# Attention features kept as float32, and split into halves later in wide pieces

### Which function is being tuned?

```python
f = 1.0 / (1.0 + np.exp(-f_logit))
for t in range(S):
    state = f[:, :, t, :, None] * state + np.einsum('bhd,bhe->bhde', k[:, :, t], v[:, :, t])
    y[:, :, t] = np.einsum('bhd,bhde->bhe', q[:, :, t], state)
...
h = x @ w_in                                    # 384 -> 2048
g = h * np.tanh(np.log1p(np.exp(h)))
x = g @ w_out                                   # 2048 -> 384
...
gate = 1.0 / (1.0 + np.exp(-(x @ w_gate)))      # 384 -> 1536
out = (gate * (x @ w_val)) @ w_out2             # 1536 -> 384
```

### Which lines change?

Attention copies the transposed features to `xraw`, plain float32, in the memory of `xlo`. The halves are made later, for one feature group of 128 rows and one tile of 512 tokens at a time: ScalarE writes `xhi`, and VectorE writes `xlo` over `xraw`. The six pieces of pass 0 are made in the drain step (B, 0); the six of each later pass during the pass before it, at units 8, 11, 14, 17, 20 and 23. The hidden matmuls wait for the pieces of their tile. The `redo` branch is changed in the same way and left out here.

```diff
+SPLIT_AT = [8 + 3 * k for k in range(TP * KC)]
...
+        at = [top[0]]
         xlo = sb("xlo", [P, KC, N_TOK], F32R)
+        xraw = sb("xraw", [P, KC, N_TOK], F32, at)
...
 # ScalarE
-            def x_high(b, n):
+            def x_rows(b, n):
                 g = b * NCH + n
                 act.wait_ge(yt_done, g + 1)
-                act.activation(xhi[:, :, bass.ds(g * C, C)], yt_ps, ACT.Copy).then_inc(xhi_done, 1)
+                act.activation(xraw[:, :, bass.ds(g * C, C)], yt_ps, ACT.Copy).then_inc(rows_done, 1)
+            def split_high(p, k, m=units):
+                if m is units:
+                    act.wait_ge(rows_done, (k // KC + 1) * (TILE // C) if isinstance(p, int) else B * NCH)
+                c, cols = k % KC, bass.ds(p * PASS + k // KC * TILE, TILE)
+                act.activation(xhi[:, c, cols], xraw[:, c, cols], ACT.Copy).then_inc(m.split_hi_done, 1)
...
-                for lag, do in ((0, gates), (1, q_halves), (3, y_rows), (4, x_high), (0, keep_total), (2, widen), (1, k_rows)):
+                for lag, do in ((0, gates), (1, q_halves), (3, y_rows), (4, x_rows), (0, keep_total), (2, widen), (1, k_rows)):
+                    if do is widen and isinstance(b, int) and (b, n) == (B, 0):
+                        for k in range(KC):
+                            split_high(0, k)
                     if at := lag_a(b, n, lag):
                         do(*at)
+                if isinstance(b, int) and (b, n) == (B, 0):
+                    for k in range(KC, TP * KC):
+                        split_high(0, k)
...
+                if i in SPLIT_AT and not isinstance(p, int):
+                    split_high(p + 1, SPLIT_AT.index(i))
...
 # VectorE
-            def x_low(b, n):
-                g = b * NCH + n
-                dve.wait_ge(xhi_done, g + 1)
-                cols = bass.ds(g * C, C)
-                dve.tensor_tensor(xlo[:, :, cols], yt_ps, xhi[:, :, cols].bitcast(F32), ALU.subtract).then_inc(xlo_done, 1)
+            def split_low(p, k, m=units):
+                c, cols = k % KC, bass.ds(p * PASS + k // KC * TILE, TILE)
+                dve.wait_ge(m.split_hi_done, p * (TP * KC) + k + 1)
+                dve.tensor_tensor(xlo[:, c, cols], xraw[:, c, cols], xhi[:, c, cols].bitcast(F32),
+                                  ALU.subtract).then_inc(m.split_done, 1)
...
-                for lag, do in ((0, suffixes), (0, k_decayed), (2, decay), (4, x_low), (0, prefixes), (0, q_decayed), (1, mask)):
+                for lag, do in ((0, suffixes), (0, k_decayed), (2, decay), (0, prefixes), (0, q_decayed), (1, mask)):
+                    if do is mask and isinstance(b, int) and (b, n) == (B, 0):
+                        for k in range(KC):
+                            split_low(0, k)
                     if at := lag_a(b, n, lag):
                         do(*at)
+                if isinstance(b, int) and (b, n) == (B, 0):
+                    for k in range(KC, TP * KC):
+                        split_low(0, k)
...
+                if i in SPLIT_AT and not isinstance(p, int):
+                    split_low(p + 1, SPLIT_AT.index(i))
...
 # TensorE, hidden
+                if j == 0:
+                    pe.wait_ge(m.split_done, p * (TP * KC) + (t + 1) * KC)
...
 # TensorE, features
-                wait(pe, xlo_done, g)
+                wait(pe, rows_done, g)
```

More of the change, by code:

```diff
@@ L197, in attention_mlp_mlp @@
         decay_done, wide_done = sem("decay_done"), sem("wide_done")
-        yt_done, xhi_done, xlo_done = sem("yt_done"), sem("xhi_done"), sem("xlo_done")
+        yt_done, rows_done = sem("yt_done"), sem("rows_done")
         col_min_done, guard_t_done, min_done, guard_done = sem("col_min_done"), sem("guard_t_done"), sem("min_done"), sem("guard_done")
@@ L203, in attention_mlp_mlp @@
         scan_done, carried, zq_done, sums_done = sem("scan_done"), sem("carried"), sem("zq_done"), sem("sums_done")
-        redo_y, redo_yt, redo_hi = sem("redo_y"), sem("redo_yt"), sem("redo_hi")
+        redo_y, redo_yt = sem("redo_y"), sem("redo_yt")
         raw_in = [sem(f"raw_in{i}") for i in range(STAGES)]
         w_hi_done, w_ready = sem("w_hi_done"), sem("w_ready")
-        Unit = namedtuple("Unit", "h_done tanh_done silu_done angle_done square_done shifted_done cubic_done g_done ghi_done g_ready")
+        Unit = namedtuple("Unit", "h_done tanh_done silu_done angle_done square_done shifted_done cubic_done g_done ghi_done g_ready split_hi_done split_done")
         units, again = (Unit(*(sem(which + name) for name in Unit._fields)) for which in ("", "again_"))
@@ L539, in redo_chunks @@
                     act.wait_ge(redo_yt, g + 1)
-                    act.activation(xhi[:, :, bass.ds(g * C, C)], yt_ps, ACT.Copy).then_inc(redo_hi, 1)
+                    act.activation(xraw[:, :, bass.ds(g * C, C)], yt_ps, ACT.Copy).then_inc(redo_free, 1)
             def again_units():
+                for k in range(TP * KC):
+                    split_high(0, k, again)
                 first_unit(again)
@@ L747, in again_units @@
             def again_units():
+                for k in range(TP * KC):
+                    split_low(0, k, again)
                 for do in (silu, cubic, finish, low):
@@ L783, in redo_scans @@
                         dve.wait_ge(carried, s + 1)
-                    dve.wait_ge(redo_hi, g + 1)
-                    cols = bass.ds(g * C, C)
-                    dve.tensor_tensor(xlo[:, :, cols], yt_ps, xhi[:, :, cols].bitcast(F32), ALU.subtract).then_inc(redo_free, 1)
             redo(dve, redo_tokens, redo_scans, again_units)
-            dve.wait_ge(xlo_done, B * NCH)
+            dve.wait_ge(rows_done, B * NCH)
             dve.memset(consts[:, 11:12], 0.0).then_inc(attention_over, 1)
@@ L955, in _ @@
             redo(pe, lambda: None, redo_sums, again_units)
-            pe.wait_ge(xlo_done, B * NCH)
+            pe.wait_ge(rows_done, B * NCH)
             def project(p, i):
```

### Where does the old version spend its time?

One profiled execution on the slowest core, in us unless ns is written; L12 is line 12 of the kernel. 1 busy time (PEld: TensorE's weight loads), 2 busy tenths in 40 slices (PEclk: granted clock), 3 DMA queues, 4 the chain that ended last, 5 costly groups with the idle time before them and its releaser, 6 DMA issues.

```text
span 1017.7 us, 14097 instructions
## 1 busy us (share of the span) xinstructions
PE 992.5 (98%) x4917; PEld 818.7 (80%) x4917; DVE 532.0 (52%) x750; ACT 512.0 (50%) x865; POOL 135.9 (13%) x150
## 2 busy tenths in 40 slices
PE   5999999999999999999999999999999999999998
PEld 4988888788878888778888788888888888888886
DVE  7999986766666666587777422222222222222221
ACT  4666666877787777787777311121311122212212
POOL 3233234100000000034444500000000000000000
PEclk9999999999999999999999999999999999999999
DMA  6666641000000000001111100000100000100001
GB/s 221 190 203 186 197 144 40 24 1 1 1 0 0 0 0 0 0 24 49 53 48 47 39 1 1 1 0 1 63 0 0 0 0 24 38 1 1 1 1 62
DMA packets 36491, 42.25 MB, mean 42 GB/s; under 512 B 2913, under 2 KB 24929, under 8 KB 36449
## 3 DMA queue, kind: packets, MB, share of 16 engines
q1 hardware_dynamic: 36448, 41.69, 13.2%
HBM read 36.96 MB, written 4.72 MB: 41 GB/s over the span
## 4 chain that ended last, share of the span: by engine, by line
PE 90%; DVE 5%; issue 2%; ACT 2%; DMA 0%; DVEq 0%; ACTq 0%
PE banks L843 28%; PE banks L845 27%; PE banks L844 27%; PE banks L867 2%; PE banks L882 2%; DVE suffix L663 1%; PE banks L887 1%; DVE prefix L680 1%; PE banks L899 1%; DVE xlo L713 1%; PE banks L909 1%; PE banks L872 1%; PE banks L894 0%; DVE probs L697 0%; ACT qt L495 0%
## 5 line engine op out<-in xcount | busy, mean ns | idle before, releaser
L843 PE MATMUL banks<-xhi,whi 128*128 (+1 forms) x720 | 284.5, 395 | 0.0
L845 PE MATMUL banks<-xhi,wlo 128*128 (+1 forms) x720 | 283.0, 393 | 0.0
L844 PE MATMUL banks<-xlo,whi 128*128 (+1 forms) x720 | 280.5, 390 | 0.0
L843 PE MATMUL banks<-ghi,whi 128*128 128x512 f32 x504 | 199.8, 396 | 5.4 <-DVE glo L653 5.0
L811 DVE TENSOR_TENSOR prod<-prod,banks 128x512 f32<-128x512 f32 x72 | 49.5, 687 | 290.2 <-PE banks L845 290.2
L845 PE MATMUL banks<-ghi,wlo 128*128 128x512 f32 x504 | 197.8, 392 | 0.0
L844 PE MATMUL banks<-glo,whi 128*128 128x512 f32 x504 | 196.4, 390 | 0.0
L845 PEld LDWEIGHTS banks<-xhi,wlo 128*128 128x128 f32 x720 | 135.1, 188 | 32.2
L844 PEld LDWEIGHTS banks<-xlo,whi 128*128 128x128 f32 x720 | 135.3, 188 | 30.8
L843 PEld LDWEIGHTS banks<-xhi,whi 128*128 128x128 f32 x720 | 135.1, 188 | 28.6
L567 ACT ACTIVATE prod<-banks 128x512 f32<-128x512 f32 x72 | 43.2, 600 | 187.6 <-PE banks L845 187.6
(11 more groups left out here) (71 smaller groups left out, 949.3 us busy)
## 6 DMA issues: line engine op xcount, KB each, us to landing
xb<-f_dram SPq DMA_DIRECT2D x24, 256.0 KB, 3.3
kb<-k_dram SPq DMA_DIRECT2D x24, 256.0 KB, 3.3
qb<-q_dram SPq DMA_DIRECT2D x24, 256.0 KB, 3.6
raw<-w_out_dram SPq DMA_DIRECT2D x28, 192.0 KB, 2.4
vb<-v_dram SPq DMA_DIRECT2D x24, 192.0 KB, 2.4
out_dram<-rows_out SPq DMA_DIRECT2D x15, 256.0 KB, 2.2
raw<-w_in_dram SPq DMA_DIRECT2D x16, 192.0 KB, 2.6
raw<-w_gate_dram SPq DMA_DIRECT2D x12, 192.0 KB, 2.5
```

Source lines behind the costliest of these rows:

```text
L843: pe.matmul(ps, hi, xh, start=first, stop=False)
L844: pe.matmul(ps, hi, xl, start=False, stop=False)
L845: return pe.matmul(ps, lo, xh, start=False, stop=last)
```

### What were the times without the change?

| | before |
|---|---|
| median of 3 runs | 1021.92 us (1021.41 to 1023.66) |
| the profiled execution: its own time, and its span | 1019.9 us, 1017.7 us |
| TensorE busy | 992.5 us (98%) |
| VectorE busy | 532.0 us (52%) |
| ScalarE busy | 512.0 us (50%) |
| GpSimd busy | 135.9 us (13%) |
| granted TensorE clock | 1.00 throughout |
| chain of waits, TensorE | 90% |
| chain of waits, VectorE | 5% |

### Did it help?

| | before | after |
|---|---|---|
| median of the timed runs (6 and 6) | 1022.12 us (1021.41 to 1025.08) | 1017.60 us (1017.23 to 1018.10) |
| the profiled execution: its own time, and its span | 1019.9 us, 1017.7 us | 1017.37 us, 1015.0 us |
| TensorE busy | 992.5 us | 992.6 us |
| VectorE busy | 532.0 us | 534.0 us |
| ScalarE busy | 512.0 us | 520.7 us |

The account below looks back on a forecast made before the run. The prediction took TensorE as the floor in attention, nearly tied with VectorE, with only its idle time to win. It summed 1021.9 - 3.4 (attention) + 0.1 (feed-forward pairs) = 1018.6 us, range 1016.4 to 1021.3 us.

Parts of the forecast that it names:

- TensorE as the floor in attention: Attention: TensorE, nearly tied with VectorE, bounds the time; only its idle time, 0.14 and 0.80 us in two windows, can be won.
- VectorE was said to fall: Attention: removing a 0.55 us subtraction from each of 24 chunks takes VectorE from about 19.6 to near 17.8 us per 20 us.
- TensorE idles 0.47 us per 20 us, so 3.1 us, and a little more: Attention: most of TensorE's 3.1 us idle time over 130 us comes back, plus a little: gain about 3.4 us.
- little more: Attention: busy matmuls also hide part of a wait, so a little is added, making the gain about 3.4 us.
- the transposes now wait for ScalarE's copy alone: Attention: TensorE's transposes no longer wait for the subtraction behind ScalarE's copy; no separate size was given.
- The three pairs: Drain: the first three of six pairs put about 2.1 us ahead of the last mask; 5.3 us of slack take it.
- The twelve pairs of the first feed-forward: First feed-forward, one pair per three units: they fit in ScalarE's and VectorE's idle time and cost about 0.1 us.
- The route to a slower kernel: First feed-forward: each of twelve pairs delays an activation's low half 0.70 us, 8.4 us in all, ending near 1026.9; slower: 0.06.

### Why was the prediction right?

The main cause of the 4.5 us (1022.12 to 1017.60 us) is that 24 subtractions of 0.55 us left VectorE's queue in the attention stage, where VectorE and TensorE were nearly tied. With 20 of them put back as plain load, and the transposes left waiting for ScalarE's copy alone as the change has it, the kernel took 1020.89 us, and the attention stretch (first transposes to first hidden matmul) 131.70 us; without them it takes 128.14 us, before the change it took 132.20 us.

- The prediction took TensorE as the floor in attention and its idle time as all that could be won. This held. VectorE lost subtractions of 13.2 us there, got six other ones (4.1 us) at the end, where it had idle time, and the stretch lost 4.06 us. The share of TensorE in the chain of waits rose from 90 to 96%, and its waits inside attention went: 1.4 us for `qt`, which ScalarE makes from a product of VectorE, and 1.3 us for the low half of the features.
- VectorE was said to fall from about 19.6 us busy to near 17.8 us in each 20 us. This step missed. The four windows from 20 to 100 us went from 19.55 to 18.98 us on average. Two parts of the difference show in the traces: the steps of the pipeline came 3% faster, so more of them lie in a window, and VectorE's product for `kb` lasted 906 ns on average instead of 777, as more of these products fell into GpSimd's work on the weights. The two engines stayed closer to a tie than forecast, and the gain came all the same: inside attention TensorE waited for neither of the two results any more.
- The size was a little short. The step was "TensorE idles 0.47 us per 20 us, so 3.1 us, and a little more": 3.4 us, to end at 1018.6 us. TensorE idled for 3.03 us, near the 3.1 us that two windows had given. Idle time fell by 2.75 us: from 3.03 us (132.00 us of window, 128.97 us busy, 24 to 156 us before) to 0.28 us (127.00 less 126.72, 26 to 153 us after). The other 1.31 of the 4.06 us stood in the profile as busy matmuls, though the work is the same. So the term that was too small is the "little more": 0.3 us in the sum, 1.31 us measured. The Trainium skill, Trainium Kernel Development and Optimization, Best Practices, advises to judge how far TensorE is from its limit by the rate of its arithmetic (MFU) and the busy share of weight loads, and not by the busy share of matmuls. Here the trace agrees: in these windows the matmuls' busy share moved from 97.7 to 99.8%, and that of the weight loads from 117.31 of 132.00 to 116.48 of 127.00 us, 88.9 to 91.7%. The second rise, 3.2% of its value, is that of the speed of the stretch (132.20 over 128.14 us); the first is 2.1%.
- That the transposes now wait for ScalarE's copy alone was counted as part of the gain. It is the smaller part. With the transposes waiting again for a VectorE instruction of 0.06 us the kernel took 1018.78 us and the stretch 129.09 us, 0.95 us more; part or all of that can be the 2.1 us that this instruction and its wait take of VectorE's own time. This split stays open.
- The three pairs (a copy and a subtraction each) ahead of the last mask in attention were said to fit in 5.3 us of slack. This held. After, the mask ends 4.8 us before its reader starts. VectorE had been idle ahead of it anyway.
- The twelve pairs of the first feed-forward were said to cost about 0.1 us. They cost nothing that can be measured: with each made twice, 8.2 us more on VectorE and 7.4 us more on ScalarE, the kernel took 1017.06 us. The route to a slower kernel, 0.70 us for each pair, did not occur: TensorE waited 5.0 us for the low halves of activations before, after, and 5.1 us with the pairs doubled.

The two profiled executions differ by 2.7 us in span and the medians by 4.5 us. The trace of before is a favourable one: its 1019.9 us are below each of 31 other runs of that kernel, the shortest of which took 1020.78 us. From 16 us on it shows full clock, while every other trace of this case has one fall to 1.2 GHz, worth about 1.5 us. A second trace of the unchanged kernel spans 1020.2 us. Against that one the changed kernel's 1015.0 us are 5.2 us shorter, but about 1.5 us of this are the longer wait for a store near the end, which the change does not touch.

### What carries over to other kernels?

Where two engines are nearly tied, work taken off one of them gains little more than the idle time of the other: here 13.2 us removed gave about 4 us, and a third of that stood in the profile as busy matmuls. Do not expect the busy share of the relieved engine to fall by what was removed: here it fell by 0.6 us per 20 us, where 1.8 us were forecast. The removed work may still have to be done; put it where both engines that do it have gaps, and test the gaps by doing the work twice there. To part the cost of a load from the cost of a wait, put each back alone, and keep the put-back wait free of work of its own.

### What did the runs show of the hardware?

From 16 us on, TensorE's granted clock fell once to 0.50 (1.2 GHz) in five of six traces, for a few us: between 16 and 22 us in the changed kernel and its three variants, after an idle time of 2.46 us, and between 130 and 136 us in the second trace of before, after one of 0.57 us; the first trace of before has the same 2.46 us of idle time and no fall. The changed kernel's stretch starts 1.60 us later with it, and the slow group in the middle took 1.5 us more. The two traces of before show that one program can have such a fall in one execution and not in another. Whether the change has a part in the early fall, which is in all four traces with it and in neither without it, is not shown. The clock alone does not explain the spread of the times either: of the changed kernel's six runs, the one with a mean clock of 1.000 was the longest, 1018.10 us. The Trainium skill, TensorE: Matmul & The Clock Gate, What's actually happening, says that the count of matmuls at the lower clock at a kernel's start varies between runs of one kernel. No two traces here show that for a start: the second group of score matmuls took 1.97 us in both traces of before.

The clock in the profile's rows does not tell all: in every trace the first eight score matmuls take 3.75 us at 9.7 to 9.9 us, after TensorE had done nothing, though the row shows 1.00 there. Eight such matmuls took 3.50 us where the rows show 0.50 for most of the time, and 1.97 us at full clock. This reads as the lower clock, which the rows do not record; "full clock throughout" for the kernel before therefore holds from its second group on.

Between 20 and 150 us a VectorE product (`kb`, 128x512) took 0.71 us or less, or 1.17 to 1.22 us, and the long ones all ran while GpSimd worked. The mask that VectorE makes from `banks` took 1.21 to 1.22 us whether GpSimd worked or not. No run here changes GpSimd's work, so the cause of the longer product is not isolated.

The chain of waits has one store near the end, for 2.26 to 2.27 us in four traces and for 3.71 and 3.74 us in two (the kernel before is in both groups): another 1.5 us of spread that the change does not touch.
